# Each head's queries and keys in their own half of the partitions, in the lead of an attention and two-layer MLP kernel

**Trace summary.** How to read it: one execution, slowest core, us unless ns; L and a number is a source line. 1 busy time by engine, 2 the same in 40 slices (tenths; PEclk the granted TensorE clock), 3 DMA queues, 4 the chain that set the end, 5 groups by cost and what they waited for, 6 DMA issues and landing times.

```text
span 614.5 us, 11581 instructions
## 1 busy us (share of the span) xinstructions
PE 607.3 (99%) x3357; PEld 525.2 (85%) x3357; DVE 462.1 (75%) x994; ACT 395.2 (64%) x826; POOL 299.0 (49%) x227
## 2 busy tenths in 40 slices
PE   8999999999999999999999999999999999999997
PEld 6887888888888888888888898989899998989895
DVE  8778888888988788854965667667886668866664
ACT  5767766666767666663454467666685656866663
POOL 7236665555556666535655425443435252434341
PEclk9999999999999999999999999999999999999999
DMA  7977553222223221013332210000010000100001
GB/s 171 227 222 239 179 154 103 69 69 69 78 75 87 71 69 44 1 35 108 105 95 81 98 36 2 0 0 1 2 70 1 0 1 2 66 5 0 0 0 69
DMA packets 20047, 41.53 MB, mean 68 GB/s; under 512 B 3040, under 2 KB 9312, under 8 KB 20000
## 3 DMA queue, kind: packets, MB, share of 16 engines
q1 hardware_dynamic: 19424, 40.75, 22.9%
q10 hardware_dynamic: 576, 0.20, 0.1%
HBM read 37.80 MB, written 3.15 MB: 67 GB/s over the span
## 4 chain that ended last, share of the span: by engine, by line
PE 96%; DVE 2%; issue 1%; ACT 0%; POOL 0%; DVEq 0%; ACTq 0%; POOLq 0%
PE ps_y L669 14%; PE ps_y L661 14%; PE ps_y L663 14%; PE ps_h L633 7%; PE ps_h L641 7%; PE ps_h L646 7%; PE ps_b L578 4%; PE ps_h L860 4%; PE ps_h L859 4%; PE ps_h L858 4%; PE ps_b L569 2%; PE ps_s L860 2%; PE ps_s L859 2%; PE ps_s L858 2%; PE ps_y L605 1%; PE ps_s L558 1%
## 5 line engine op out<-in xcount | busy, mean ns | idle before, releaser
L661 PE MATMUL ps_y<-g_hi,wout_hi 128*128 128x512 f32 x384 | 150.2, 391 | 0.1
L663 PE MATMUL ps_y<-g_hi,wout_lo 128*128 128x512 f32 x384 | 149.9, 390 | 0.0
L669 PE MATMUL ps_y<-g_lo,wout_hi 128*128 128x512 f32 x384 | 106.1, 397 | 0.0
L1616 POOL TENSOR_TENSOR k_lo<-qk_raw,qk_hi 128x512 fp32r<-128x512 f32 x31 | 46.0, 1484 | 92.4 <-DVE qk_hi L1152 92.4
L1634 POOL TENSOR_TENSOR wout_lo<-w_raw,wout_hi 128x512 fp32r<-128x512 f32 x48 | 65.0, 1353 | 45.5 <-ACT wout_hi L1001 45.5
L661 PEld LDWEIGHTS ps_y<-g_hi,wout_hi 128*128 128x128 f32 x384 | 72.2, 188 | 15.0 <-issue 0.5
L663 PEld LDWEIGHTS ps_y<-g_hi,wout_lo 128*128 128x128 f32 x384 | 72.2, 188 | 14.3
L669 PEld LDWEIGHTS ps_y<-g_lo,wout_hi 128*128 128x128 f32 x384 | 69.9, 188 | 12.8
L1628 POOL TENSOR_TENSOR win_parts<-w_raw,win_parts 128x512 fp32r<-128x512 f32 x48 | 70.1, 1461 | 16.4 <-ACT win_parts L897 13.5
L1447 DVE TENSOR_SCALAR g_hi<-square,gate 128x512 fp32r<-128x512 f32 x48 | 32.9, 686 | 53.1 <-ACT square L1027 53.1
L1081 ACT ACTIVATE relu<-h_sums 128x512 f32<-128x512 f32 x48 | 30.4, 633 | 59.7 <-DVE h_sums L1512 57.4
(11 more groups left out here) (191 smaller groups left out, 1514.6 us busy)
## 6 DMA issues: line engine op xcount, KB each, us to landing
w_raw<-w_in SPq DMA_DIRECT2D x32, 512.0 KB, 3.7
qk_raw<-qk_in SPq DMA_DIRECT2D x67, 192.0 KB, 3.3
values<-v_in SPq DMA_DIRECT2D x40, 132.0 KB, 2.1
out<-staged SPq DMA_DIRECT2D x12, 256.0 KB, 2.4
w_raw<-qk_in SPq DMA_DIRECT2D x4, 192.0 KB, 5.5
qk_raw<-qk_in SPq DMA_DIRECT2D x4, 128.0 KB, 3.3
w_raw<-qk_in SPq DMA_DIRECT2D x4, 128.0 KB, 2.7
values<-v_in SPq DMA_DIRECT2D x6, 66.0 KB, 2.4
```

The lines of the kernel that those rows point to most:

```text
L661: nc.tensor.matmul(ps_y[:, k, 0:n], wout_hi[:, j % 2, k * P:(k + 1) * P], g, start=bank_read is not None, stop=False)
L663: nc.tensor.matmul(ps_y[:, k, 0:n], wout_lo[:, j % 2, k * P:(k + 1) * P], g, start=False, stop=False)
L669: nc.tensor.matmul(ps_y[:, k, 0:n], wout_hi[:, j % 2, k * P:(k + 1) * P], g_lo[:, j % 2, 0:n], start=False, stop=stop).then_inc(down_done, 1)
L1616: nc.gpsimd.tensor_tensor(k_lo[:, slot], qk_raw[:, j, QC:], qk_hi[:, slot, QC:], ALU.subtract).then_inc(k_lo_done, 1)
```

**Timings so far.**

- time, median of 3 (lowest to highest): 616.73 us (616.61 to 616.75)
- profiled execution's own time: 616.41 us
- its span: 614.5 us
- PE busy: 607.3 us (99%)
- PEld (weight loads) busy: 525.2 us (85%)
- DVE / ACT / POOL busy: 462.1 / 395.2 / 299.0 us
- HBM read / written: 37.80 / 3.15 MB

**Reference program.**

```python
def _attn_ref(q, k, v, n_global, n_local):      # 2 sequences, 8 heads, 768 tokens, head_dim 64
    scores = scale * np.matmul(q, k.transpose(0, 1, 3, 2))
    rel = pos[:, None] - pos[None, :]
    is_global = pos[None, :] < n_global         # 8
    is_local = (rel >= 0) & (rel < n_local)     # 96
    keep = is_global | is_local
    dist = np.where(is_global & ~is_local, n_local, np.abs(rel))
    scores = np.where(keep, scores - slopes * dist, -1e9)
    a = np.exp(scores - max(scores))
    return (a / (sum(a) + 1e-9)) @ v

def reference(...):                             # all float32
    x = attn_out as (1536 tokens, 512)
    g = s * relu(x @ w_in) ** 2 + b             # 512 -> 2048
    x = g @ w_out                               # 2048 -> 512
    return (relu(x @ w2_in) ** 2) @ w2_out      # the same shapes again
```

**Modification.** The host lays out a second copy of the lead's queries and keys, `lead_in`, in which the first head of a pair has rows 0 to 63 and the second head rows 64 to 127. A lead pair is loaded as 128 rows of 256 or 384 elements in place of 64 rows of 512 or 768 elements. Each score product contracts over the 64 rows of its own head, and the two heads' scores go to two different PSUM banks. Four banks hold scores (two pairs), two hold the value products, and one is left for the transposes, so that the transposes of pair n wait for the copy of pair n-1, where they waited for that of pair n-2. No partition is zeroed, on any engine.

```diff
@@ placement, and the load on the DMA queue
         def led_qk(n):
             c = place(n)
-            return qk_raw[:, c] if c < HP else w_raw[:, 2 * HP + c - HP, 0:QC + KCOL]
-        def led_columns(n):
-            return QC + KCOL if n >= SP_PAIRS else QC + WIN
+            return (qk_raw[:, c] if c < HP else w_raw[:, 2 * HP + c - HP])[:, 0:P + WIN]
+        def led_keys(n):
+            return WIN if n >= SP_PAIRS else P
+        LED_SCORES = ((ps_s, ps_y[:, 1]), (ps_y[:, 0], ps_h[:, 0]))
+        LED_OUT = (ps_y[:, 2], ps_y[:, 3])
...
-                sp.dma_start(led_qk(n)[0:D, 0:led_columns(n)], qk_in[n, :, 0:led_columns(n)]
+                sp.dma_start(led_qk(n)[:, 0:P + led_keys(n)], lead_in[n, :, 0:P + led_keys(n)]
@@ TensorE
-            def led_score_products(n, bank):
-                if n < HP:
-                    pe.wait_ge(pad_zeroed[n // 2], n % 2 + 1)
-                elif n < SP_PAIRS:
-                    pe.wait_ge(pad_zeroed[2], n // 2 - 1)
-                else:
-                    pe.wait_ge(pad_zeroed[2], 3 if place(n) < HP else 4)
+            def led_score_products(n):
                 pe.wait_ge(lead_loaded[place(n)], 16 * (n // PLACES + 1))
                 wait(pe, scores_read, 2 * (n - 1))
-                qk = led_qk(n)
                 for h in range(2):
-                    q = qk[:, h * P:(h + 1) * P]
-                    if n < SP_PAIRS:
-                        last = nc.tensor.matmul(bank[:, h * P:(h + 1) * P], q, qk[:, QC + h * P:QC + (h + 1) * P],
-                                                start=True, stop=True)
-                    else:
-                        last = nc.tensor.matmul(blocks(bank, h), q, window(qk, h), start=True, stop=True)
+                    qk = led_qk(n)[h * D:(h + 1) * D]
+                    last = nc.tensor.matmul(LED_SCORES[n % 2][h][:, 0:led_keys(n)], qk[:, 0:P],
+                                            qk[:, P:P + led_keys(n)], start=True, stop=True)
                 last.then_inc(scores_ready, 1)
...
-                t_bank, v_bank = (ps_b, ps_y[:, 1]), (ps_y[:, 2], ps_y[:, 3])
                 def turn(n):
-                    wait(pe, pt_copied, n - 1)
+                    wait(pe, pt_copied, n)
...
-                    transpose_probs(n, n % HP, t_bank[n % 2], n < SP_PAIRS)
+                    transpose_probs(n, n % HP, ps_b, n < SP_PAIRS)
@@ ScalarE
-            for j in (2, 3):
-                nc.scalar.memzero(qk_raw[D:P, j, 0:QC + WIN]).then_inc(pad_zeroed[1], 1)
@@ VectorE
-            for j in (0, 1):
-                nc.vector.memset(qk_raw[D:P, j, 0:QC + WIN], 0.0).then_inc(pad_zeroed[0], 1)
...
-                        out=scores[:, j % 2, h * WIN:h * WIN + keys], in0=bank[:, h * keys:(h + 1) * keys],
+                        out=scores[:, j % 2, h * WIN:h * WIN + keys], in0=heads[h][:, 0:keys],
@@ GpSimd
-                pool.wait_ge(pad_zeroed[2], 4)
...
-            def zero_places():
-                for j in (0, 2):
-                    nc.gpsimd.memset(w_raw[D:P, 2 * HP + j:2 * HP + j + 2, 0:QC + WIN], 0.0).then_inc(pad_zeroed[2], 1)
-                nc.gpsimd.memset(qk_raw[D:P, :, QC + WIN:], 0.0).then_inc(pad_zeroed[2], 1)
-                nc.gpsimd.memset(w_raw[D:P, 2 * HP:3 * HP, QC + WIN:QC + KCOL], 0.0).then_inc(pad_zeroed[2], 1)
@@ host
+    def lead(q, k, k_before):
+        pairs = 4 * (H // 2) + 1
+        return np.concatenate([a.reshape(-1, 2, P, D)[:pairs] for a in (q, k, k_before)], axis=2).transpose(
+            0, 1, 3, 2).reshape(pairs, 2 * D, 3 * P)
```

More of the change, by code:

```diff
@@ L21, with block_mixed_stack @@
 DROPPED = -1.0e9
-def block_mixed_stack(nc, B, H, S, D, F, qk_in, v_in, w_in, sb_in, n_in, ident_in, out):
+def block_mixed_stack(nc, B, H, S, D, F, qk_in, lead_in, v_in, w_in, sb_in, n_in, ident_in, out):
     DM = H * D
@@ L181, in block_mixed_stack @@
         zeros_ready = sem("zeros_ready")
-        pad_zeroed = [sem("pad_zeroed_dve"), sem("pad_zeroed_act"), sem("pad_zeroed_pool")]
         n_ready = sem("n_ready")
@@ L680, in _ @@
             pe.wait_ge(ident_loaded, 16)
-            lead_banks = (ps_s, ps_y[:, 0])
             for n in range(2):
-                led_score_products(n, lead_banks[n])
+                led_score_products(n)
             keep_clock(2)
             def lead():
-                t_bank, v_bank = (ps_b, ps_y[:, 1]), (ps_y[:, 2], ps_y[:, 3])
                 def weigh(n):
                     wait(pe, rows_ready, n - 1)
-                    led_value_products(n, v_bank[n % 2])
+                    led_value_products(n, LED_OUT[n % 2])
                 def turn(n):
-                    wait(pe, pt_copied, n - 1)
+                    wait(pe, pt_copied, n)
                     if n == LED:
-                        transpose_scaled(n, n % HP, t_bank[n % 2])
+                        transpose_scaled(n, n % HP, ps_b)
                         return
-                    transpose_probs(n, n % HP, t_bank[n % 2], n < SP_PAIRS)
+                    transpose_probs(n, n % HP, ps_b, n < SP_PAIRS)
                 def close(tile):
@@ L714, in lead @@
                 for n in range(2, LED + 1):
-                    led_score_products(n, lead_banks[n % 2])
+                    led_score_products(n)
                     if n % HP == 0 and n > HP:
@@ L949, in lead @@
             def lead():
-                t_bank, s_bank = (ps_b, ps_y[:, 1]), (ps_s, ps_y[:, 0])
                 def copy_led(n):
-                    copy_pt(n, n, t_bank[n % 2], 2 * P if n < SP_PAIRS else 4 * P)
+                    copy_pt(n, n, ps_b, 2 * P if n < SP_PAIRS else 4 * P)
                 def split_xk_hi(k, bank, columns):
@@ L964, in lead @@
                     if n == LED:
-                        exponentials_to_scale(n, n, s_bank[n % 2])
+                        exponentials_to_scale(n, n, ps_s)
                     else:
@@ L1155, in split_qk, with negated_scores @@
                                         ALU.subtract).then_inc(q_lo_done, 1)
-            def negated_scores(n, j, bank, first_tile=False):
+            def negated_scores(n, j, heads, first_tile=False):
                 wait(dve, probs_ready, 2 * (n - 1))
@@ L1269, in lead @@
             def lead():
-                s_bank, v_bank = (ps_s, ps_y[:, 0]), (ps_y[:, 2], ps_y[:, 3])
                 def split_xk_lo(k, bank, columns):
@@ L1277, in normalise_led @@
                 def normalise_led(n):
-                    normalise(n, n % HP, n // HP, v_bank[n % 2])
+                    normalise(n, n % HP, n // HP, LED_OUT[n % 2])
                 for n in range(LED + 1):
@@ L1283, in lead @@
                         dve.wait_ge(bias_ready, n - SP_PAIRS + 1)
-                    negated_scores(n, n % HP, s_bank[n % 2], n < SP_PAIRS)
+                    negated_scores(n, n % HP, LED_SCORES[n % 2], n < SP_PAIRS)
                     if n < HP - 1:
@@ L1297, in lead @@
                 normalise_led(LED - 3)
-                scale_probs(LED, LED, s_bank[LED % 2])
+                scale_probs(LED, LED, ps_s)
                 normalise_led(LED - 2)
@@ L1463, in step @@
                 if new:
-                    negated_scores(n, j, ps_s)
+                    negated_scores(n, j, (ps_s[:, 0:WIN], ps_s[:, WIN:]))
                 if new and u and is_first(g) and j == 1:
@@ L1660, in _ @@
                 pool.wait_ge(flag_ready, 1)
-                zero_places()
                 window_bias()
@@ L1719 @@
         "qk_in": np.ascontiguousarray(qk_in),
+        "lead_in": np.ascontiguousarray(lead(by_tile(q), by_tile(k), before(k))),
         "v_in": np.ascontiguousarray(v_in),
```

**After the run.** About level: a run takes 0.14% less time than it did.

| | before | after |
|---|---|---|
| time, median of 20 (lowest to highest) | 616.66 us (616.42 to 616.84) | 615.78 us (615.55 to 616.07) |
| ratio, 95% interval | | 0.9986 (0.998 to 0.9993) |
| profiled execution's own time / span | 616.41 / 614.5 us | 615.79 / 614.0 us |
| PE / PEld busy | 607.3 / 525.2 us | 607.0 / 520.7 us |
| DVE / ACT / POOL busy | 462.1 / 395.2 / 299.0 us | 459.7 / 393.7 / 295.5 us |

What follows compares the result with a forecast made beforehand. The lead was taken as bound mostly by VectorE from 5.5 us, then wholly by TensorE from about 22 to 36 us. Gains of 1.2 + 0.65 - 0.2, about 1.7 us, gave 615.0 us, range 612.6 to 616.8.

Steps and rivals of the forecast that it cites:

- The copy's term of 0.65 us: VectorE's copy at 7.91 us, on the chain: without GpSimd's zeroing, read as a mutual hold-up, it is 0.65 us shorter.
- My other step: Zeroing other than GpSimd's: off the chain, since the first scores follow eight clock-keeping products of 3.26 us, which stay.
- The term for the side-by-side products: Lead's score products: only the middle two overlap in part, 0.13 us off each of nine 256-key pairs, 1.2 us.
- The 0.2 us for the single transpose bank: Lead's transposes wait for the previous copy: no cost in the TensorE-bound stretch, perhaps 0.2 us lost before it.
- The strongest way to the other side that I named: Lead: no head overlap leaves 0.45 us; one transpose bank costs 0.1 us more on each of eight pairs; 617.1 us.

**Why the prediction came out near the time, and where its steps were wrong.**

I forecast 615.0 us with a range of 612.6 to 616.8. The kernel went from 616.66 to 615.78 us, a gain of 0.88 where I had summed 1.7. The gain lies in the lead, the attention of the first four tiles of tokens, in which a turn is one pair of heads.

**The main cause is that GpSimd no longer zeroes.** With GpSimd's zeroing alone put back into the changed kernel, in places that the lead leaves unused, it took 616.66 us, beside 616.76 us for the kernel before on the same chip. With the zeroing of all three engines back it took 616.69 beside 616.65. So without this part the rest of the change (the products side by side, the banks and the new loads) gained nothing that shows. In the run with GpSimd's zeroing VectorE's copy of a 128x128 table took 0.94 us while the last zeroing ran; without the zeroing it takes 0.24. The copy stands in VectorE's order ahead of the masks that GpSimd's bias tables wait for, so that chain started at 9.73 us with the zeroing and at 9.01 us without. The Trainium skill, "SBUF — State Buffer", section "Who interferes with whom", states that a VectorE copy can take a port pair shared with GpSimd, and that the later one then waits for the whole of the other's instruction. The trace agrees: the copy started after the last zeroing, 8.30 against 8.13 us, and ended right behind it, 9.24 against 9.15 us. That the ports are the reason is not tested apart from this. The zeroing was not taken out of the kernel before with its 128-row products kept, so what it is worth there is not shown.

**The copy's term of 0.65 us was right in size.** I read it from a copy of 0.95 us that overlapped a zeroing of 1.02 us, and called it a mutual hold-up on the chain. The copy became 0.71 us shorter (0.95 to 0.24), and the start of the bias chain moved by the 0.68 to 0.72 us that the two runs with zeroing show. It was hardly mutual: GpSimd's zeroings took 0.94 to 1.02 us with or without a copy beside them, and only the copy was stretched. The way to the end time was also another one. I had the gain run on through VectorE; after the change the chain runs from the copy through GpSimd's bias tables until 19.9 us. My other step, that the zeroing by VectorE and ScalarE is off the chain, was right: 616.69 us with it and 616.66 without.

**The term for the side-by-side products was wrong in count and in mechanism, and right for one turn by luck.** I expected 0.13 us for each of nine pairs, 1.2 us, because only the middle two of four passes would overlap. In the stretch where TensorE is the limit a turn went from 2.20 to 2.06 us, so 0.14. But:

- The overlap is complete. The two heads' passes start 0.01 us apart. The Trainium skill, "TensorEngine Tiling (Array Packing)", section "Tiling Modes", states that different tiles of the array can run loads and products in parallel. The trace agrees, for both float32 passes.
- Most of it is given back at the changes between 128-row and 64-row products. In the kernel before with its products cut to 64 rows in one half, so that nothing overlapped, a turn took 2.49 us in place of 2.20: 0.29 us for going into the 64-row form and out of it, once each. The overlap gains 0.43 against that run, and the difference is the 0.14. The first 64-row pass took 0.32 us and the next 0.22, and the transposes' weight load began only with the transposes. The Trainium skill, "TensorEngine Tiling (Array Packing)", section "Tiling Modes", states under "Key Properties" that a change of tiling mode drains the TensorE. The trace agrees: the value products ahead of the change took 0.10 us more, and behind the last 64-row pass no weight load ran for 0.33 us.
- Only four turns had TensorE as their limit, not nine. My own reading put that stretch at 22 to 36 us, and only five pairs' scores run in it before the change (at 22.77, 25.53, 27.73, 29.92 and 32.12 us); behind the first of them the changed kernel waits for VectorE. From the scores of pair 13 (25.53 us before, 25.22 after) to the value products that start at 36.59 and 35.64 us, the lead got 0.64 us shorter, where I had 1.2. In the earlier turns of 256 keys other engines were the limit, and what they gained was lost again in the wait told below.

**The 0.2 us for the single transpose bank was wrong; it is nothing.** The kernel before with one bank and its wait took 616.67 us beside 616.65. In one early turn the transposes started 0.11 us later, but the value products behind them waited for VectorE and started when they did with two banks.

**Two things were not in the sum.** First, the load of the two window sizes lands 2.1 us after its issue in place of 1.6, and VectorE's table work begins at 2.95 us in place of 2.58. The two runs with zeroing put back show what that does: VectorE's copy and the bias chain behind it start 0.35 to 0.39 us later in them than in the kernel before. The late landing is there in all the traces with the new layout of the loads and not in those with the old one. That it comes from these loads is argued, not shown: with the small load first on its queue it landed no earlier. What the loads' shape does to it stays open. Second, the 12 operations of GpSimd's bias chain became the limit. VectorE was ready for pair 10 at 19.3 us and waited 0.7 us for a table. With two of the multiplications cut to 8 of their 256 columns, which leaves two heads' bias incomplete, the kernel took 615.24 us, 0.54 us less than the changed kernel. So that much of what the rest of the change made room for could not be used.

**The ledger in the traces.** At VectorE's first work on pair 2 the changed kernel is 0.33 us ahead: 0.71 gained on the copy, 0.38 lost to the late sizes. At pair 9 it is 0.62 us ahead (17.57 against 18.19), so 0.29 came in the turns between; how much of that is the shorter products no run separates. The wait for GpSimd's table at pair 10 takes this back, and at the scores of pair 13 it is 0.31. Then 0.64 on TensorE, together 0.95 us at 35.64 us, near the 0.88 us of the medians. The two profiled executions differ by 0.62 us (616.41, below its kernel's median of 616.66, and 615.79); the 0.33 us between that and 0.95 were not followed further. With GpSimd's zeroing back, the same place of the lead comes at 36.36 us, 0.23 before the kernel before, while the medians show a difference of 0.10; so small an amount is inside their intervals of 0.1%.

The strongest way to the other side that I named, no overlap of the heads together with a costly transpose bank, did not come about in either half.

**What to carry to other kernels.**

Before counting the gain of two 64-row products side by side, set against it the change into that form and out of it: here four passes a turn won 0.43 us by the overlap and the two changes cost 0.29 of it. More such products between two changes should pay better, which no run here tried. Look for short work on GpSimd that overlaps a VectorE copy on the chain: here GpSimd's zeroing, of which only the last 1 us met the copy, decided the whole gain of 0.9 us. Count a gain per turn only over turns whose chain lies wholly on the engine that gets faster, and ask which engine, ready last, will take its place ahead of them.

**What the runs showed of the hardware that I had not expected.**

- Two 64-row float32 products in different halves start within 0.01 us of each other in both passes. A pass of 256 keys takes 0.22 us in the 64-row form and 0.23 in the 128-row form; the first one behind 128-row products takes 0.32.
- One change from 128-row to 64-row products and back cost 0.29 us a turn, spread over the scores (0.14), the transposes (0.05) and the value products (0.10).
- A load of 2 KB took 2.1 us to land even as the first on its queue, in a kernel whose other loads go to 128 rows, and 1.6 to 1.7 us where they went to 64.
- VectorE's copy of 128x128 float32 took 0.94 us beside GpSimd's zeroing and 0.24 us without it. An operation on 128x96 that started together with a zeroing took 1.04 us in place of 0.27.
